# An attention, MLP and routed-experts kernel: second product two steps behind the first, low parts on POOL, attention scores in pairs

### Which function is being tuned?

```python
# attention: 4 batches, 8 heads, 576 positions, 64 dims, window 128
scores = scale * np.matmul(q, k.transpose(0, 1, 3, 2))
scores = np.where(mask, scores + bias[None], -1000000000.0)
scores = scores - np.max(scores, axis=-1, keepdims=True)
attn = np.exp(scores)
attn = attn / (np.sum(attn, axis=-1, keepdims=True) + 1e-09)
return np.matmul(attn, v).astype(np.float32)
# MLP: 2304 tokens, 512 -> 2048 -> 512
h = x @ w_in
g = np.maximum(h, 0.0) + alpha * np.minimum(h, 0.0)
return (g @ w_out).astype(np.float32)
# experts: 512 -> 1024 -> 512, 8 of them
logits = x @ w_gate
order = np.argsort(-logits.flatten())
for idx in order:
    tok, e = (int(idx) // E, int(idx) % E)
    if assigned[tok] >= 0 or counts[e] >= cap:
        continue
    assigned[tok] = e
    counts[e] += 1
for e in range(E):
    mask = assigned == e
    h = np.maximum(x[mask] @ w1[e], 0.0)
    out[mask] = h @ w2[e]
```

### Which lines change?

In the experts, the second product of a step now comes two steps behind the first (`e_hi` and `e_lo` get three buffers), the transposes stand behind the step's first product, VectorE makes only the first four low halves of the weights, the one-hot table is put into the list as two stages of its own, the placing of an expert's rows moves into the next expert's routing for all but the first and last, and weight splits of an expert are put into the list only 16 yields after its first load. In the attention, the scores of two steps are computed in one run into two halves of the banks, and the low part of the probabilities is put right behind the normalization.

```diff
-LEAD, LANDING = 8, 12
+LEAD, LANDING = 8, 16
+NE = 3
...
                 put("max", n + 1)
-                put("scores", n + 2)
+                if n % 2 == 0 and done < span[0]:
+                    put("scores", n + 2)
                 put("keep_p", n - 1)
                 put("keep_x", n - 2)
                 if n % 2 and 2 <= (n + 3) // 2 < NPIECE:
                     split_qkv((n + 3) // 2)
                 put("norm", n)
+                put("low_p", n - 1)
             else:
                 put("exp", n + 1)
-                put("low_p", n - 1)
                 put("turn_p", n)
+                if n % 2 == 0 and done >= span[0]:
+                    put("scores", n + 2)
                 put("low_x", n - 2)
                 put("values", n - 1)
...
         put("label", k)
         yield from rest(2)
-        if k > 2:
+        if k > 1:
             place(k - 1)
...
         put("rank", k)
-        if k < 2:
+        for part in range(2):
+            yield
+            put("hot", k, part)
+        if k in (0, E - 1):
+            yield from rest(WAIT_HOT if k else 0)
             place(k)
-        yield from rest(WAIT_HOT)
-        if k == E - 1:
-            place(k)
-            yield from rest(WAIT_TOKENS)
+        yield from rest(WAIT_TOKENS)
...
                 if j1 == 0:
                     put("number", k1)
+                    arrival[k1] = LANDING if k1 else 0
                 put("load_e", issued)
                 issued += 1
             for h in range(2):
-                while ("gather", 0) not in have:
+                while ("gather", 0) not in have or arrival[k] > 0:
                     yield
...
-        for m in range(E * F2T + 1):
+        for m in range(E * F2T + 2):
             k, f = divmod(m, F2T)
...
-                elif f > 1 and rows:
-                    write_rows(*rows.pop(0), (f + 1) % 2)
-                    yield
-                elif turns and landed.get(k + 1, 1) <= 0:
-                    turn(*turns.pop(0), (f + 1) % 2)
-                    yield
                 ready("split_e", k * PIECES + (1 if f < F2T // 2 else 3), 1)
-                b, before = on_bank(f % 2, "e_lo", m + 1)
+                b, before = on_bank(m % 2, "e_lo", m + 1)
                 for part in range(4):
                     plan.append(("e_up", k, f, part, before if part == 0 else None))
                     yield
+                if f > 2 and rows:
+                    write_rows(*rows.pop(0), (m + 1) % 2)
+                    yield
+                elif turns and landed.get(k + 1, 1) <= 0:
+                    turn(*turns.pop(0), (m + 1) % 2)
+                    yield
                 plan.append(("relu", k, f))
-            if m:
-                k, f = divmod(m - 1, F2T)
+            if m >= 2:
+                k, f = divmod(m - 2, F2T)
                 ready("split_e", k * PIECES + DT + f // 2, 1)
...
 def split_on_dve(i):
 
-
-    return i if i < DT else DT + max(0, (i - 2 * PIECES + 5) // 8)
+    return min(i, DT)
...
         def scores_of(n, j):
-            return bank[4 + j][:rows_of(steps[n][1]), 0:len(key_blocks(n)) * P]
+            return bank[4 + j][:rows_of(steps[n][1]), n % 2 * 2 * P:(n % 2 * 2 + len(key_blocks(n))) * P]
...
-                    for m, (q, k) in enumerate(((q_hi, kv_hi), (q_lo, kv_hi), (q_hi, kv_lo))):
-                        for j in range(2):
-                            part = slice(j * DH, (j + 1) * DH)
-                            keys = k[part, slots[0]:slots[-1] + 1:max(1, slots[-1] - slots[0]), 0, c, :]
-                            done = t.matmul(bank[4 + j][:, 0:len(slots) * P], q[part, p % 2, c, :], keys, start=m == 0,
-                                            stop=m == 2)
+                    for c in range(2):
+                        for m, (q, k) in enumerate(((q_hi, kv_hi), (q_lo, kv_hi), (q_hi, kv_lo))):
+                            for j in range(2):
+                                part = slice(j * DH, (j + 1) * DH)
+                                keys = k[part, slots[0]:slots[-1] + 1:max(1, slots[-1] - slots[0]), 0, c, :]
+                                done = t.matmul(bank[4 + j][:, c * 2 * P:(c * 2 + len(slots)) * P], q[part, p % 2, c, :], keys,
+                                                start=m == 0, stop=m == 2)
                     done.then_inc(scored, 1)
...
-                    if n >= 2:
-                        s.wait_ge(e_down_done, DT * (n - 1))
+                    if n >= NE:
+                        s.wait_ge(e_down_done, DT * (n - NE + 1))
                     s.wait_ge(e_up_done, n + 1)
-                    s.activation(e_hi[:, n % 2, :], bank[n % 2][:, :CAP], ACT.Relu).then_inc(e_hi_done, 1)
+                    s.activation(e_hi[:, n % NE, :], bank[n % 2][:, :CAP], ACT.Relu).then_inc(e_hi_done, 1)
...
+                elif stage == "hot":
+                    part, = more
                     v.wait_ge(dve_own, at["slot_i"])
-                    for part in range(2):
-                        rows = slice(part * TT // 2, (part + 1) * TT // 2)
-                        v.tensor_tensor(hot[:, rows, :], slot_i[:, rows].unsqueeze(2).to_broadcast([P, TT // 2, SLOTS]),
-                                        slot_no.unsqueeze(1).to_broadcast([P, TT // 2, SLOTS]), ALU.is_equal).then_inc(r_hot, 1)
+                    rows = slice(part * TT // 2, (part + 1) * TT // 2)
+                    v.tensor_tensor(hot[:, rows, :], slot_i[:, rows].unsqueeze(2).to_broadcast([P, TT // 2, SLOTS]),
+                                    slot_no.unsqueeze(1).to_broadcast([P, TT // 2, SLOTS]), ALU.is_equal).then_inc(r_hot, 1)
```

More of the change, by code:

```diff
@@ L123, in split_weights @@
             next_w += 1
+    span = [2 * (steps_before(c) + 4) for c in range(NCHUNK)]
     split_qkv(0)
     split_qkv(1)
-    span = [2 * (steps_before(c) + 4) for c in range(NCHUNK)]
     for n in range(span[0]):
@@ L168, in expert_plan @@
     gathers = []
-    landed = {}
+    landed, arrival = {}, {}
     freed = [None, None]
@@ L256, in beside @@
         next(routing, None)
-        for k in landed:
-            landed[k] -= 1
+        for left in (landed, arrival):
+            for k in left:
+                left[k] -= 1
         if gathers:
@@ L379, in build @@
         xgT_hi, xgT_lo = (sb("xgT_" + n, [P, 2, DT, CAP], f32r, top) for n in ("hi", "lo"))
-        e_hi, e_lo = (sb("e_" + n, [P, 2, CAP], f32r, top) for n in ("hi", "lo"))
+        e_hi, e_lo = (sb("e_" + n, [P, NE, CAP], f32r, top) for n in ("hi", "lo"))
         oT = sb("oT", [P, DT, CAP], f32, top)
@@ L505, in mlp @@
                 if stage == "scores":
-                    p, c = n // 2, n % 2
-                    slots = key_blocks(n)
-                    if n >= 1:
+                    p, slots = n // 2, key_blocks(n)
+                    if n:
                         t.wait_ge(maxed, n)
                     t.wait_ge(qkv_lo, 2 * (p + 1))
-                    for m, (q, k) in enumerate(((q_hi, kv_hi), (q_lo, kv_hi), (q_hi, kv_lo))):
-                        for j in range(2):
-                            part = slice(j * DH, (j + 1) * DH)
-                            keys = k[part, slots[0]:slots[-1] + 1:max(1, slots[-1] - slots[0]), 0, c, :]
-                            done = t.matmul(bank[4 + j][:, 0:len(slots) * P], q[part, p % 2, c, :], keys, start=m == 0,
-                                            stop=m == 2)
+                    for c in range(2):
[5 more added lines that the diff above has]
+                                                start=m == 0, stop=m == 2)
                     done.then_inc(scored, 1)
@@ L698, in experts @@
                             t.wait_ge(e_lo_done, k * F2T + f + 1)
-                        done = t.matmul(bank[2 + o][:, :CAP], w[:, k % 2, f, o * P:(o + 1) * P], x[:, f % 2, :],
+                        done = t.matmul(bank[2 + o][:, :CAP], w[:, k % 2, f, o * P:(o + 1) * P], x[:, (k * F2T + f) % NE, :],
                                         start=f == 0 and m == 0, stop=f == F2T - 1 and m == 2)
@@ L712, in mlp @@
                     if n >= 2:
-                        s.wait_ge(scored, 2 * n - 2)
+                        s.wait_ge(scored, n - 1)
                     if n >= NKV:
@@ L859, in mlp @@
                         v.wait_ge(p_turned, n - 1)
-                    v.wait_ge(scored, n + 1)
+                    v.wait_ge(scored, n // 2 + 1)
                     for j in range(2):
@@ L1006, in experts @@
                     v.wait_ge(e_hi_done, n + 1)
-                    v.scalar_tensor_tensor(e_lo[:, n % 2, :], bank[n % 2][:, :CAP], 0.0, e_hi[:, n % 2, :], ALU.max,
+                    v.scalar_tensor_tensor(e_lo[:, n % NE, :], bank[n % 2][:, :CAP], 0.0, e_hi[:, n % NE, :], ALU.max,
                                            ALU.subtract).then_inc(e_lo_done, 1)
```

### What did one profiled run look like?

The page is one execution under the profiler, slowest core; times in us unless marked ns, Lnnn a source line. Parts: engine busy times, 40 slices in busy tenths (PEclk is TensorE's granted clock), DMA queues, the critical chain, the costliest instruction groups (busy, mean ns, idle before and its releaser), DMA issues.

```text
span 980.5 us, 18920 instructions
## 1 busy us (share of the span) xinstructions
PE 888.9 (91%) x6939; PEld 793.5 (81%) x6939; DVE 516.0 (53%) x1775; ACT 419.7 (43%) x1178; POOL 415.1 (42%) x426
## 2 busy tenths in 40 slices
PE   4879999999999999999999999739798979999995
PEld 3668888888898888887888889528687878899995
DVE  5767557555455566564655433353565466633311
ACT  5756455444344435453444221131343424454531
POOL 5578233233232323342332222043554746687731
PEclk9899999999999999999999999759898989999998
DMA  6343111110111001111000010060533443466401
GB/s 193 107 146 115 35 53 47 41 33 18 54 30 39 25 30 54 33 34 54 17 17 23 1 39 1 22 196 19 178 127 117 137 131 125 145 202 192 153 17 33
DMA packets 35500, 74.37 MB, mean 76 GB/s; under 512 B 4816, under 2 KB 5072, under 8 KB 35408
## 3 DMA queue, kind: packets, MB, share of 16 engines
q1 hardware_dynamic: 31088, 62.79, 20.0%
q0 software_dynamic: 3072, 9.44, 3.2%
q10 hardware_dynamic: 1248, 0.92, 0.3%
HBM read 63.70 MB, written 9.44 MB: 75 GB/s over the span
## 4 chain that ended last, share of the span: by engine, by line
PE 78%; DVE 13%; issue 3%; DMA 2%; POOL 1%; ACT 1%; ACTq 0%; DVEq 0%; SPq 0%; POOLq 0%
PE bank L560 21%; PE bank L573 17%; PE bank L682 10%; PE bank L699 9%; PE bank L539 5%; PE bank L528 4%; PE bank L515 4%; PE bank L611 3%; DVE prob L862 2%; DVE hot L993 2%; DVE hid L895 2%; PE bank L588 1%; DVE pT_lo L879 1%; DVE w_lo L1029 1%; PE bank L651 1%
## 5 line engine op out<-in xcount | busy, mean ns | idle before, releaser
L1057 POOL TENSOR_TENSOR h_lo<-hid,h_hi 128x256 fp32r<-128x256 f32 x144 | 106.3, 738 | 339.3 <-ACT h_hi L757 339.1
L895 DVE TENSOR_SCALAR hid<-bank,alpha 128x256 f32<-128x256 f32 x144 | 69.6, 483 | 225.5 <-PE bank L560 225.3
L757 ACT ACTIVATE h_hi<-hid 128x256 fp32r<-128x256 f32 x144 | 60.0, 417 | 278.9 <-PE bank L573 274.5
L1029 POOL TENSOR_TENSOR w_lo<-ew_stage,w_hi 128x512 fp32r<-128x512 f32 x110 | 139.0, 1286 | 77.7 <-ACT w_hi L794 77.2
L573 PE MATMUL bank<-wo_hi,h_hi 128*128 128x512 f32 x288 | 118.5, 411 | 0.0
L573 PE MATMUL bank<-wo_hi,h_lo 128*128 128x512 f32 x288 | 113.6, 394 | 0.0
L573 PE MATMUL bank<-wo_lo,h_hi 128*128 128x512 f32 x288 | 113.0, 392 | 0.0
L560 PE MATMUL bank<-x_hi,wi_hi 128*128 128x256 f32 x576 | 96.3, 290 | 0.0
L560 PE MATMUL bank<-x_lo,wi_hi 128*128 128x256 f32 x576 | 92.7, 283 | 0.0
L560 PE MATMUL bank<-x_hi,wi_lo 128*128 128x256 f32 x576 | 92.7, 283 | 0.0
L560 PEld LDWEIGHTS bank<-x_hi,wi_hi 128*128 128x128 f32 x576 | 84.4, 191 | 8.8 <-issue 0.2
(11 more groups left out here) (142 smaller groups left out, 2011.8 us busy)
## 6 DMA issues: line engine op xcount, KB each, us to landing
ew_stage<-moe_w SPq DMA_DIRECT2D x64, 512.0 KB, 3.9
raw<-qkv SPq DMA_DIRECT2D x40, 384.0 KB, 3.1
y_rows<-w_raw SPq DMA_DIRECT2D x18, 256.0 KB, 2.0
w_raw<-moe_w_in SPq DMA_DIRECT2D x16, 256.0 KB, 3.2
w_raw<-moe_w_out SPq DMA_DIRECT2D x16, 256.0 KB, 3.0
bias<-c_bias ACTq DMA_DIRECT2D x1, 768.0 KB, 6.2
xg<-y_rows,tok_idx POOLq DMA_INDIRECT x24, 3.8
result<-o_row,tok_idx POOLq DMA_INDIRECT x24, 3.2
```

Of the source, the lines that this page charges most:

```text
L757: s.activation(h_hi[:, n % 2, :], hid[:, n % 2, :], ACT.Copy).then_inc(h_hi_done, 1)
L895: step(v.tensor_scalar(hid[:, k, :], h, 0.0, alpha[:, f:f + 1], ALU.min, ALU.mult))
L1029: eng.tensor_sub(half_of(w1_lo, w2_lo, n, h), ew_stage[:, n % NSTAGE, h * D:(h + 1) * D], half_of(w1_hi, w2_hi, n, h)).then_inc(signal, 1)
L1057: g.tensor_sub(h_lo[:, n % 2, :], hid[:, n % 2, :], h_hi[:, n % 2, :]).then_inc(h_lo_done, 1)
```

### How long did it take before?

| what | value |
|---|---|
| time, median of 3 runs | 977.49 us (973.49 to 979.68) |
| the profiled execution | 982.33 us, its span 980.5 us |
| TensorE (PE) busy | 888.9 us, 91% |
| VectorE (DVE) / ScalarE (ACT) / POOL busy | 516.0 / 419.7 / 415.1 us |
| PE busy from 0 to 100 us | 75.7 us |
| PE busy from 600 to 660 us (routing of the first expert) | 36.60 us |
| PE busy from 660 to 960 us (experts) | 275.21 us |
| POOL busy from 860 to 880 us | 17.34 us |
| POOL low half of an expert's weights | 1287 ns each, x108 |
| VectorE low half of an expert's weights | 1743 ns each, x14 |

### What was expected?

TensorE, busy for 91% of the span, was taken as the bound, with gains only where it stands still. Terms 7 + 5 + 4 + 6 - 4 = 18 us off 977.5 gave 959.5, predicted as 960 us, range 945 to 974.

### What happened to the run time?

Change in run time: -3.5%.

The changed kernel takes 943.19 us (median of 4 runs, 942.53 to 944.09) where the kernel before takes 975.49 us (4 runs, 971.69 to 979.68): ratio 0.9647, 95% interval 0.9608 to 0.9685. That is 32 us less, faster than the 945 us at the low end of the forecast's range; the forecast was 960 us.

A forecast was written before the change was run, and what follows sets the result against it.

The forecast's parts named there:

- The attention: Attention: TensorE's waits for pT_lo (12.5 us) and the maxima (10.0 us), mostly first-chunk latency that stays; 6 of 22.5 us gained.
- The near-full TensorE: Whole kernel: TensorE busy 91% of the span, nearly full from about 100 to 590 us, so gains only where it stands.
- The longest pause among the experts: Experts: VectorE, waiting for weights to make a low part, makes the one-hot table late; 7 of 10.1 us taken back.
- The low halves on POOL: Experts: low parts of 4.23 and 3.32 us on VectorE take 1.29 us each on POOL; 5 us gained for all experts.
- The transposes behind the first product: Experts: transposes wait 6.1 us for e_lo; put behind the first product they should save 4 us.
- the distance of two steps is worth little: Experts: the second product does not wait for its low part, so its extra step is worth little by itself.
- Given back: Experts: transposes' bank used again sooner, second expert's rows fetched later, about 14 more low parts on POOL; 4 us lost.
- The way to a slower kernel: Experts: busy POOL delivers low parts late to five experts, some 5 us each, giving about 985 us; slower by over 1%: 0.09.

### Why the direction was right and the size little more than half

The main cause of the gain is that TensorE no longer stands behind stages that were put into another engine's in-order list too early or in the wrong place. Three edits of the change do that: the attention's stages placed sooner or later (15.7 us when made alone), the low halves of the experts' weights taken from VectorE (9.7 us when made alone; putting them back into the changed kernel cost 16.7 us), and the wait of 16 yields before an expert's weights are split (leaving it out of the changed kernel cost 10.9 us, of which its trace shows 5.6 us among the experts). These overlap and don't add up to the 32 us; the split of the one-hot table and the later placing of rows were not tried alone. The forecast was 960 us by a sum of 18 us; 943.2 us were measured.

**The attention, counted at 6 us: the term that failed most.** Made alone, the attention's edits brought 15.7 us (10 to 21). The forecast added up the idle time that the waits show, 22.5 us before the change, and gave most of it to the latency of the first chunk, which would stay. The second half was right: the first chunk ended at 89.28 us before and 89.34 us after, and the two waits in it stayed (14.8 us before, 17.9 us after). But from 90 to 590 us the two waits of before show only 7.8 us of idle time (total us, times, longest us):

```profile
PE bank L515 <- DVE tiny L862: 5.2, 13, 0.4
PE bank L528 <- DVE pT_lo L879: 2.6, 8, 0.3
```

The trace lost 19.8 us there, between the 9th and the 144th low half of the hidden values. Two things were left out. A stop costs more than its idle column: the ends of matmuls are modelled, so a stop shown as 0.41 us was 0.56 us of lost issue. And a run of scores costs time around it that no wait shows: from the start of the matmul ahead of it to the start of the one behind it, a run of six score matmuls without a stop took 0.75 us and a run of twelve 1.11 us (medians of the traces), so one pair costs less than two single runs. With the stages moved but the scores not in pairs the MLP's stretch was 14.1 us shorter, and the pairs brought the other 5.7. The near-full TensorE that the forecast began from was no bound on this: TensorE was busy for 98.14 of the 100 us from 300 to 400 us, and the whole stretch still gave up 3.7% of its time (531.06 to 511.26 us). The Trainium skill, "Perfetto Trace Analysis", section "Identifying the Most-Contended Engine", says that matmul busy time is a poor measure of how near TensorE is to its limit and that the busy share of weight loads is a better one. This trace agrees: weight loads stood at 86.02 us of those 100 and went to 89.31, 3.8% more.

**The longest pause among the experts, counted at 7 us: the size was near, the engine was wrong.** At that place TensorE's wait for the one-hot table went from 6.4 to 0.7 us, though all its waits for the table fell only from 10.1 to 6.4 us, with nine waits in place of five. The forecast said that VectorE waited for weights to make a low half. In the trace of before, VectorE's low half came after the one-hot table, at 693.14 us; it was ScalarE that stood, as its rows and VectorE's show (start us, us, what, idle time before it):

```profile
687.30 0.63 ACT L794 ACTIVATE w_hi<-ew_stage 128x512 fp32r<-128x512 f32 x1 [10.11 <-DMA ew_stage<-moe_w]
687.84 0.39 ACT L815 ACTIVATE e_hi<-bank 128x288 fp32r<-128x288 f32 x1
```

```profile
688.26 0.46 DVE L1007 SCALAR_TENSOR_TENSOR e_lo<-bank,e_hi 128x288 fp32r<-128x288 f32 x1 [4.39 <-ACT e_hi L815]
```

ScalarE's split of the next expert's weights was ahead of the running expert's ReLU in its list and waited 10.11 us for the load; VectorE waited for the ReLU, the table came late, TensorE stood 6.4 us. With the low halves alone on POOL that pause stayed, 6.3 us. What removes it is the wait of 16 yields before the splits, an edit that the forecast did not weigh at all: without it the changed kernel's ScalarE stood for 10.00 us again, and TensorE for 1.86 and 1.55 us of the 6.4.

**The low halves on POOL, counted at 5 us: too small.** The forecast took two of them from the chain, of 4.23 and 3.32 us, and set POOL's 1.29 us against each. The same chain held a third, which it did not count (start us, us, what):

```profile
929.06 3.10 DVE w_lo L1029
```

With three the same sum gives 6.8 us. Alone the edit brought 9.7 us, with 6 to 13 as the interval. The forecast also put nothing on the work after a stop, which can run at the granted clock's lower level. The chain of before has 12 matmuls of the first product right after a stop of 2.12 us that ended at 901.07 us, those of the next step, and 12 right after a stop of 1.90 us that ended at 932.58 us:

```profile
901.53 2.87 PE bank L682 x12
906.53 1.61 PE bank L682 x12
933.04 1.61 PE bank L682 x12
```

After the first stop the granted clock fell to 0.50, after the second it stayed at 1.00. What this is worth over all experts is not shown: in three traces with the same experts' code TensorE spent 23.9, 28.3 and 32.4 us at the lower level. Why putting the halves back costs 16.7 us, more than removing them alone brought, was not isolated; one half on VectorE lasted 5.04 us there, the longest of before 4.32 us, and TensorE spent 38.4 us of the experts' stretch at the lower level, against 10.2 us in the changed kernel.

**The transposes behind the first product, counted at 4 us: not seen.** With the order of before put back, one step of distance included, the kernel took 944.1 us, 0.9 us more, and TensorE had no wait on `e_lo` at all; the changed kernel itself has one of 1.2 us. What took most of those waits away is the low halves: with these alone on POOL they fell from 6.1 to 2.1 us, and the two that went, 2.12 and 1.90 us, each came right after a stretched low half. Of the 1.49 us wait that was left it is only argued what took it away: in the trace of before it came right after both parts of the one-hot table (2.01 us in one piece, at 786.52 us), which the change splits. The table's split alone was not tried. That the distance of two steps is worth little was said by the forecast and held for the total time.

**Given back, counted at 4 us, and the way to a slower kernel.** Of what the forecast named here, the nearer reuse of the transposes' bank, the later fetch of rows and a fuller POOL, no cost was seen on its own. What the change does cost stands at the two ends of the experts: 1.6 us after the last `e_lo`, where the second product is now two steps behind (16.24 us against 14.65, and 14.62 with the order put back), and 1.7 us between the MLP and the first `e_lo` (45.67 against 43.94), whose cause was not looked for. The way to a slower kernel was that POOL would deliver low parts late. POOL is fuller than before and TensorE does not mind (the changed kernel, 840 to 860 us: busy us of TensorE, its weight loads, VectorE, ScalarE and POOL, then the granted clock):

```profile
840.00:860.00 20.00, 20.00 (x157) 19.99 (x156) 3.52 (x9) 11.83 (x28) 19.18 (x17) 1.00 0.64 196
```

### What carries over to other kernels?

Where engines walk one planned list in order, ask of every stage what it makes the *next* stage of the same engine wait for: a split put in before its load has landed holds up an unrelated ReLU. Price a stop of TensorE by the starts of matmuls before and after it, not by the idle column, look at the granted clock of what follows it, and don't take a stretch with 98% busy matmuls for full. Keep subtractions of two SBUF tensors off VectorE while POOL makes a row of the same kind, if latency-bound work stands behind them.

### What did the runs show of the hardware?

A subtraction of two SBUF tensors (128x512, fp32) on VectorE took 0.69 us while POOL stood, and up to 5.04 us while POOL ran the same operation several times in a row; it then ended about 0.5 us after POOL's last one (in the changed kernel with low halves on VectorE again, POOL's four ran from 822.53 to 827.47 us, VectorE's one from 822.98 to 828.02). The Trainium skill, "SBUF — State Buffer", section "Who interferes with whom", says that a VectorE instruction with two SBUF inputs contends with a GpSimd instruction that reads SBUF, over a shared read interface. The trace agrees, with 5.04 against 0.69 us, and shows more than one instruction's length of blocking: VectorE got through only when POOL's row of four had ended. In that row each subtraction of POOL began before the one ahead had ended, by the profile's rough spans of POOL. Where they show a pause of 0.04 us between two of POOL's (897.54 to 897.58 us, the same trace), VectorE's subtraction got through and took 1.07 us, and POOL's next took 1.64 us instead of some 1.27.

In the same trace, after a stop of 5.16 us, TensorE had a granted clock of 0.50 from 828 to 836 us, the 1.2 GHz level, so that pause cost more than its own length. Not every stop did: after one of 1.90 us at 932 us in the kernel before the granted clock stayed at 1.00.
